# Output stage of a fused attention, expert and feed-forward kernel: groups of 3, 4, 4, 4 and 3 row blocks, written out, in place of six groups of 3 in a loop

## The edit

The number of groups falls from six to five: the first and the last keep three blocks, the three between them have four, so that their up products have 512 moving columns. All five are written out, with no loop. The gathered rows have three buffers in place of two, and the running maximum lies in a tile that the stages before used (`d.rows`), since it is 512 wide now. The waits count blocks by the groups' start positions.

```diff
-G = 3
+G = 4
...
+    d.sizes = [3, 4, 4, 4, 3]
+    d.starts = [sum(d.sizes[:g]) for g in range(len(d.sizes))]
...
-        yg = [d.yg, sb("y_gathered1", [P, G, DM])]
+        yg = [d.yg, sb("y_gathered1", [P, G, DM]), sb("y_gathered2", [P, G, DM])]
+        yg = [yg[g] for g in (0, 1, 2, 1, 0)]
...
-        m = sb("max_so_far", [P, 2, GW])
+        m = d.rows
...
-        def groups(eng, step):
-
-            step(0, 0, False, first=True)
-            step(1, 1, False)
-            with eng.Fori(1, NG // 2 - 1) as i:
-                for p in range(2):
-                    step(i * 2 + p, p, False)
-            step(NG - 2, 0, False)
-            step(NG - 1, 1, True)
+        def width(g):
+            return d.sizes[g] * P
+
+        def groups(step):
+            for g in range(NG):
+                step(g, g % 2, g == NG - 1, first=g == 0)
...
                 if g >= 2:
-                    count(pool, xT_done, G * (g - 1))
-                gather_group(nc, d, yg[g % 2], g)
+                    count(pool, xT_done, d.starts[g - 1])
+                gather_group(nc, d, yg[g], g)
...
-                for i in range(G):
-                    count(pe, out_copied, g * G + max(i - 1, 0))
+                for i in range(d.sizes[g]):
+                    count(pe, out_copied, d.starts[g] + max(i - 1, 0))
                     rows = slice(i * P, (i + 1) * P)
-                    products(psD[:, (p * G + i) % 2, :],
+                    products(psD[:, i % 2, :],
...
-                        products(psU[:, (p * U + 3 * f + w) % 4, 0:GW],
-                                 [(*weight(f, w, c), xh[:, p, c, :], xl[:, p, c, :]) for c in range(KD)]
+                        products(psU[:, (p * U + 3 * f + w) % 4, 0:width(g)],
+                                 [(*weight(f, w, c), xh[:, p, c, 0:width(g)], xl[:, p, c, 0:width(g)])
+                                  for c in range(KD)]
                                  ).then_inc(up_done, 1)
                     if f == 0 and not first:
                         down(g - 1, 1 - p)
-                    if 1 <= f <= G and not last:
+                    if not last and 1 <= f <= d.sizes[g + 1]:
                         turn(g + 1, 1 - p, f - 1)
```

More of the change, by code:

```diff
@@ L67, in build @@
     d.NT = d.N // P + d.E - 1
+    d.sizes = [3, 4, 4, 4, 3]
+    d.starts = [sum(d.sizes[:g]) for g in range(len(d.sizes))]
+    assert sum(d.sizes) == d.N // P and max(d.sizes) == G
     d.F2 = wf.shape[1] // (4 * d.KD)
@@ L144, in build @@
         d.wa_l = keep("wa_low", [P, d.KA, d.FC], F32R)
-        d.yg = keep("y_gathered0", [P, G, d.DM])
+        d.yg = keep("y_gathered0", [P, d.sizes[0], d.DM])
         d.y = keep("y", [P, 2, d.DM])
@@ L1220, in gather_group @@
 def gather_group(nc, d, yg, g):
-    for i in range(G):
-        t = g * G + i
+    for i in range(d.sizes[g]):
+        t = d.starts[g] + i
         nc.gpsimd.indirect_dma_start(yg[:, i, :], None, d.ys_dram,
@@ L1540, in output @@
     K2 = F2 // P
-    NG = N // (G * P)
+    NG = len(d.sizes)
     GW = G * P
@@ L1574, in out_runs @@
             return [(slice(0, TAIL), tail(2 * i)), (slice(TAIL, P), tail(2 * i + 1))]
-        def groups(eng, step):
-            step(0, 0, False, first=True)
-            step(1, 1, False)
-            with eng.Fori(1, NG // 2 - 1) as i:
-                for p in range(2):
-                    step(i * 2 + p, p, False)
-            step(NG - 2, 0, False)
-            step(NG - 1, 1, True)
+        def width(g):
[3 more added lines that the diff above has]
+                step(g, g % 2, g == NG - 1, first=g == 0)
         def count(eng, signal, n):
-            if not (isinstance(n, int) and n == 0):
+            if n:
                 eng.wait_ge(signal, n + 1)
@@ L1628, in x_high @@
             def x_high(g, p, i):
-                count(act, xT_done, g * G + i + 1)
-                if not (isinstance(g, int) and g < 2):
+                count(act, xT_done, d.starts[g] + i + 1)
+                if g >= 2:
                     count(act, up_done, (g - 1) * U)
@@ L1636, in out_copies @@
             def out_copies(g, p):
[L1637 to L1643, removed]
+                for i in range(d.sizes[g]):
+                    n = d.starts[g] + i
+                    count(act, down_done, n + 1)
+                    count(act, out_stored[n % 2], n // 2 * 16)
+                    nc.scalar.activation(o[:, n % 2, :], psD[:, i % 2, :], ACT.Copy,
+                                         scale=d.gate[:, n:n + 1]).then_inc(out_copied, 1)
             def step(g, p, last, first=False):
@@ L1649, in step @@
                         count(act, h_lo, g * K2 + (f - 1))
-                    nc.scalar.activation(m[:, f % 2, :], psU[:, (p * U + 3 * f) % 4, 0:GW], ACT.Copy
+                    nc.scalar.activation(m[:, f % 2, 0:width(g)], psU[:, (p * U + 3 * f) % 4, 0:width(g)], ACT.Copy
                                          ).then_inc(first_copied, 1)
@@ L1655, in step @@
                     count(act, max2_done, g * K2 + f + 1)
-                    nc.scalar.activation(hh[:, f, :], m[:, f % 2, :], ACT.Copy).then_inc(h_hi, 1)
+                    nc.scalar.activation(hh[:, f, 0:width(g)], m[:, f % 2, 0:width(g)], ACT.Copy).then_inc(h_hi, 1)
                     if first:
@@ L1660, in step @@
                                              ).then_inc(piece_high, 1)
-                    if 1 <= f <= G and not last:
+                    if not last and 1 <= f <= d.sizes[g + 1]:
                         x_high(g + 1, 1 - p, f - 1)
-            for i in range(G):
+            for i in range(d.sizes[0]):
                 x_high(0, 0, i)
-            groups(act, step)
-            out_copies(NG - 1, 1)
+            groups(step)
+            out_copies(NG - 1, (NG - 1) % 2)
         def vector(dve):
             def x_low(g, p, i):
-                count(dve, x_hi, g * G + i + 1)
+                count(dve, x_hi, d.starts[g] + i + 1)
                 at = slice(i * P, (i + 1) * P)
@@ L1677, in step @@
                 for f in range(K2):
-                    s = m[:, f % 2, :]
+                    s = m[:, f % 2, 0:width(g)]
                     count(dve, first_copied, g * K2 + f + 1)
                     count(dve, up_done, g * U + 3 * f + 2)
-                    nc.vector.tensor_tensor(s, psU[:, (p * U + 3 * f + 1) % 4, 0:GW], s, ALU.max
+                    nc.vector.tensor_tensor(s, psU[:, (p * U + 3 * f + 1) % 4, 0:width(g)], s, ALU.max
                                             ).then_inc(max1_done, 1)
@@ L1684, in step @@
                     count(dve, up_done, g * U + 3 * f + 3)
-                    nc.vector.tensor_tensor(s, psU[:, (p * U + 3 * f + 2) % 4, 0:GW], s, ALU.max
+                    nc.vector.tensor_tensor(s, psU[:, (p * U + 3 * f + 2) % 4, 0:width(g)], s, ALU.max
                                             ).then_inc(max2_done, 1)
                     count(dve, h_hi, g * K2 + f + 1)
-                    nc.vector.tensor_tensor(hl[:, f, :], s, hh[:, f, :].bitcast(F32), ALU.subtract
+                    nc.vector.tensor_tensor(hl[:, f, 0:width(g)], s, hh[:, f, 0:width(g)].bitcast(F32), ALU.subtract
                                             ).then_inc(h_lo, 1)
@@ L1694, in step @@
                                                 ).then_inc(piece_low, 1)
-                    if 1 <= f <= G and not last:
+                    if not last and 1 <= f <= d.sizes[g + 1]:
                         x_low(g + 1, 1 - p, f - 1)
-            for i in range(G):
+            for i in range(d.sizes[0]):
                 x_low(0, 0, i)
-            groups(dve, step)
+            groups(step)
         def tensor(pe):
             def turn(g, p, i):
-                pe.wait_ge(d.gathered[p][i], (g // 2) * 16 + 16)
-                count(pe, x_lo, g * G + max(i - 1, 0))
+                pe.wait_ge(d.gathered[p][i], 16 * sum(d.sizes[k] > i for k in range(p, g + 1, 2)))
+                count(pe, x_lo, d.starts[g] + max(i - 1, 0))
                 for c in range(KD):
-                    last = nc.tensor.transpose(psX[:, i % 2, c * P:(c + 1) * P], yg[p][:, i, c * P:(c + 1) * P],
+                    last = nc.tensor.transpose(psX[:, i % 2, c * P:(c + 1) * P], yg[g][:, i, c * P:(c + 1) * P],
                                                d.ident[:, :])
@@ L1722, in down @@
             def down(g, p):
-                last = isinstance(g, int) and g == NG - 1
+                last = g == NG - 1
                 if not last:
                     count(pe, h_lo, g * K2 + K2)
-                if isinstance(g, int) and g == 0:
+                if g == 0:
                     pe.wait_ge(piece_low, K2)
-                for i in range(G):
-                    count(pe, out_copied, g * G + max(i - 1, 0))
+                for i in range(d.sizes[g]):
+                    count(pe, out_copied, d.starts[g] + max(i - 1, 0))
                     rows = slice(i * P, (i + 1) * P)
-                    products(psD[:, (p * G + i) % 2, :],
```

(7 more changed lines are left out.)

## What the kernel has to compute

```python
def reference(q, k, v, f, moe_..., moe2_w1, moe2_w2, moe2_w3, moe2_w_out):
    attn = _attn_ref(q, k, v, f)                  # (4, 8, 576, 64)
    x = attn.transpose(0, 2, 1, 3).reshape(2304, 512)
    x = _moe_ref(x, ...)                          # 8 experts, 512 -> 1024 -> 512, times a gate
    h = np.maximum(np.maximum(x @ w1, x @ w2), x @ w3)    # w1, w2, w3: 512 x 768
    return h @ w_out                              # w_out: 768 x 512
```

## Baseline

| part of the profile | number |
| --- | --- |
| TensorE matmul, busy | 861.0 us, 98% of the span |
| TensorE's share of the chain that ended last | 94% |
| output stage, 600 to 840 us: TensorE busy | 240.00 us of 240 |
| same: VectorE busy, ScalarE busy | 58.12 us, 46.41 us |
| granted TensorE clock, 600 to 840 us | 1.00 |
| mean time in the records of an up matmul, 384 columns | 334 to 338 ns |
| mean time in the records of a down matmul, 512 columns | 389 to 390 ns |
| VectorE maximum, 128 x 384 | 557 to 558 ns |
| ScalarE copy of an up product, 128 x 384 | 490 ns |
| ScalarE copy of a down product, 128 x 512 | 690 ns |

### One profiled run, no edit

The page is one execution under the profiler, slowest core; times in us unless marked ns, Lnnn a source line. Parts: engine busy times, 40 slices in busy tenths (PEclk is TensorE's granted clock), DMA queues, the critical chain, the costliest instruction groups (busy, mean ns, idle before and its releaser), DMA issues.

```text
span 878.9 us, 16950 instructions
## 1 busy us (share of the span) xinstructions
PE 861.0 (98%) x5129; PEld 780.6 (89%) x5130; DVE 418.2 (48%) x925; ACT 353.1 (40%) x684; POOL 268.9 (31%) x277
## 2 busy tenths in 40 slices
PE   8999999999889999999999999999999999999998
PEld 7999999999768888888888888799999999999997
DVE  5777777778867644718974000145131312213121
ACT  4666666676745344334433443233211212121111
POOL 4433333544265554546554433301010100000000
PEclk8999999999999999999999999999999999999999
DMA  6556557874465634536664110333010100000001
GB/s 170 139 150 164 152 149 193 242 205 121 131 239 162 209 107 168 155 120 226 208 194 160 36 48 25 104 101 108 37 37 37 27 22 25 1 36 1 37 1 37
DMA packets 53272, 98.44 MB, mean 112 GB/s; under 512 B 23721, under 2 KB 27177, under 8 KB 53233
## 3 DMA queue, kind: packets, MB, share of 16 engines
q1 hardware_dynamic: 46336, 80.36, 31.0%
q0 software_dynamic: 3440, 11.27, 4.3%
q10 hardware_dynamic: 3456, 6.29, 1.9%
HBM read 79.67 MB, written 18.24 MB: 111 GB/s over the span
## 4 chain that ended last, share of the span: by engine, by line
PE 94%; DMA 2%; DVE 1%; ACT 1%; issue 1%; POOL 0%; SPq 0%; ACTq 0%; DVEq 0%
PE m_psY L1465 16%; PE m_psH L1465 15%; PE o_psU L1717 9%; PE o_psU L1719 9%; PE o_psU L1718 9%; PE psO L900 7%; PE psT L878 5%; PE psS L855 3%; PE o_psD L1719 3%; PE o_psD L1718 3%; PE o_psD L1717 3%; PE psS L856 2%; PE psO L895 2%; PE m_psT L1492 2%; PE psT L910 2%; DMA rows<-x_dram,token_at 1%
## 5 line engine op out<-in xcount | busy, mean ns | idle before, releaser
L1465 PE MATMUL m_psH<-wexp,m_x_high 128*128 x400 | 103.7, 401 | 1.1 <-ACT m_x_high L1401 1.0
L1360 POOL TENSOR_TENSOR m_h_low<-hT,m_h_high 128x512 fp32r<-128x512 f32 x48 | 78.7, 1662 | 76.2 <-ACT hT L1413 76.1
L1465 PE MATMUL m_psY<-wexp,m_h_high 128*128 x400 | 99.8, 402 | 0.9 <-ACT m_h_high L1412 0.9
L746 ACT ACTIVATE prob<-negs,rowmin 128x128 f32<-128x128 f32 (+2 forms) x144 | 83.4, 580 | 40.3 <-DVE rowmin L579 21.7
L1717 PE MATMUL o_psU<-x_high,wb_high 128*128 128x384 f32 x288 | 97.5, 339 | 0.0
L1719 PE MATMUL o_psU<-x_high,wb_low 128*128 128x384 f32 x288 | 96.3, 334 | 0.0
L1718 PE MATMUL o_psU<-x_low,wb_high 128*128 128x384 f32 x288 | 96.2, 334 | 0.0
L994 DVE TENSOR_TENSOR wexp<-raw,wexp 128x1024 fp32r<-128x1024 f32 x60 | 92.0, 1537 | 1.9
L1465 PEld LDWEIGHTS m_psY<-wexp,m_h_high 128*128 128x128 f32 x400 | 73.6, 189 | 17.4 <-issue 1.2
L1465 PEld LDWEIGHTS m_psH<-wexp,m_x_high 128*128 128x128 f32 x400 | 73.4, 188 | 17.2 <-issue 1.5
L1298 DVE CAST wexp<-raw 128x1024 fp32r<-128x1024 f32 x56 | 53.1, 949 | 67.4 <-PE m_psY L1465 65.8
(11 more groups left out here) (204 smaller groups left out, 1822.0 us busy)
## 6 DMA issues: line engine op xcount, KB each, us to landing
raw<-in_w SPq DMA_DIRECT2D x64, 512.0 KB, 4.8
qk_raw<-in_qk SPq DMA_DIRECT2D x64, 288.0 KB, 4.2
ys_dram<-y ACTq DMA_DIRECT2D x24, 256.0 KB, 2.0
vT_sb<-in_vT SPq DMA_DIRECT2D x16, 288.0 KB, 3.8
raw<-in_wf SPq DMA_DIRECT2D x6, 768.0 KB, 4.6
v_sb<-in_v SPq DMA_DIRECT2D x32, 128.0 KB, 2.6
out_rows_dram<-out_rows SPq DMA_DIRECT2D x16, 256.0 KB, 2.0
x_dram<-xall SPq DMA_DIRECT2D x3, 768.0 KB, 5.6
```

The lines of the kernel that those rows point to most:

```text
L746: nc.scalar.activation(prob[b][:, 0:keys_of[b]], negs[b][:, :], ACT.Exp, bias=rowmin[b][:, :], scale=-1.0).then_inc(exp_done, 1)
L1360: nc.gpsimd.tensor_tensor(hl[:, half, :], hT[:, half, :], hh[:, half, :].bitcast(F32), ALU.subtract).then_inc(h_lo, 1)
L1465: return nc.tensor.matmul(out, rows[:, c, :], cols, start=start, stop=stop)
```

## Expected

TensorE, never idle in the output stage, was taken to set the end by its matmuls' number and spacing. 864 x 0.1735 = 149.9 us becomes 648 x 0.2275 = 147.4 us, 2.5 us less: 877.5 us, range 876.6 to 879.0 us.

## On the chip

The edit hardly moved the run time (-0.39%).

The changed kernel takes 877.83 us in the median of 8 runs (877.09 to 880.12), against 880.45 us of the kernel before in the median of 8 (879.72 to 884.19). The ratio is 0.9961 with a 95% interval of 0.9948 to 0.9974: faster by 0.39%, or 3.4 us with 2.3 to 4.6 us as its interval; the two medians are 2.6 us apart.

A forecast was written before the change was run, and what follows sets the result against it.

The forecast's parts named there:

- TensorE is never idle in the output stage: Output stage: only the number of TensorE's matmuls and the distance between their starts set the end.
- the fixed part of 216 matmuls: Middle blocks' up products: 864 matmuls of 384 columns become 648 of 512, saving 2.5 us (0.9 to 3.1 us).
- a side step, on when the gathers come: Gathers of the second and third group come earlier and closer together while the first group's weight pieces still load.
- The price of a 512-column up matmul: Distance between matmul starts at 512 columns, read from the down products: 0.2275 us, against 0.1735 us at 384.
- fixed part of about 13 ns: Each matmul: a third more columns costs 31% more, not 33%, so about 13 ns do not depend on columns.
- That the loop brought nothing: Output stage: writing out the loop gains nothing, since a step takes 51.09 us both written out and around the loop.
- That the longer copies and maxima stay hidden: Copies and maxima of 512 columns take 0.5 to 0.7 us against 2.7 us for twelve matmuls; nothing should reach TensorE.
- The strongest way to the other side: First two steps: gathers delay weight pieces, or a copy is late; TensorE waits some 4 us, giving about 881.5 us.

## Afterwards

### Why the prediction was right

The prediction held that TensorE is never idle in the output stage, and that the change saves nothing but the fixed part of 216 matmuls, since 864 of 384 columns become 648 of 512. That part of it was right; a side step, on when the gathers come, was not. It gave 2.5 us less and 877.5 us, in 876.6 to 879.0 us. Measured were 877.83 us, 2.6 us between the medians, and 2.68 us in the stage by the two traces. The main cause of the gain is the number of up matmuls, each of which costs, with its weight load, about 13 ns beside its columns. With every 512-column matmul made as two of 256, in the same groups, the stage took 8.1 us more for 648 matmuls more, 12.5 ns each; and 216 times 12.5 ns is 2.7 us, the gain. With nine groups of two blocks a step took 34.97 us, which its matmuls and transposes fill, with nothing left for the group itself.

- **The price of a 512-column up matmul was taken from the down products**, which have the same width and the same three kinds of product but other operands. They gave 0.2275 us. A step with four blocks (from the first transposes of one group to those of the next) took 67.20 us; less 72 down matmuls at 0.2275 us and 16 transposes at 0.11 us, 49.06 us are left for 216 up matmuls, 0.2271 us each. The loan was good to 0.4 ns, and 648 x 0.4 ns = 0.26 us is about the difference between the 2.5 us forecast and the 2.68 us found. The "fixed part of about 13 ns" does not follow from the number that the sum used: 0.1735 us at 384 and 0.2275 us at 512 columns give 11.5 ns, and 216 times that is the 2.5 us; with 0.2266 us, the distance of the later down products, it would be 14.2 ns. So the 13 ns that it stated, close to what was measured, is not what its sum went by.
- **The cost is linear in the columns.** The three widths had distances of 0.1200 us (256), 0.1735 us (384) and 0.2267 us (512). From 256 to 512 columns it grows by 0.1067 us, 0.417 ns a column, which is one column per cycle at the granted clock of 1.00, the 2.4 GHz level. At that rate the columns alone take 0.1067, 0.1600 and 0.2133 us, so 13.3, 13.5 and 13.4 ns are left. The Trainium skill, "TensorE: Matmul & The Clock Gate", section "Back-to-back issue gap", gives the columns at 2.4 GHz plus about 2.5 ns for an isolated matmul; by that figure 216 matmuls less would save an estimated 0.5 us. The traces agree with the form and not with the size: here, where every matmul has its own weight load, 13 ns are measured, and the measurement decides. The same section's sustained spacing of about 131 ns at 512 columns, for a stream of weight loads and matmuls, is not seen here either; it was 227 ns.
- **That the loop brought nothing** was read from equal steps of 51.09 us inside and outside it, and held. With six groups of three, written out, and with the new buffers, the kernel took 880.58 us beside 880.2 us, ratio 1.0 (0.9986 to 1.0014), and the stage took 305.43 us in the traces of both.
- **That the longer copies and maxima stay hidden** held: they take 599 and 692 ns where twelve matmuls take 2.7 us, and TensorE's idle time from 575 to 872 us is zero.
- **The strongest way to the other side** was that the gathers of the second and third group come earlier and closer together and delay the weight pieces, or that a copy is late, until TensorE waits for some 4 us. Once the up matmuls ran, TensorE did not wait at all, and the step on the gathers was wrong: they came neither earlier nor closer together. These are GpSimd's gathers in the kernel before (start us, us, what):

```profile
564.79 0.94 POOL L1224 DMA_INDIRECT y_gathered<-ys_dram,token_pos  x1 [11.69 <-PE m_psY L1465]
...
571.04 0.94 POOL L1224 DMA_INDIRECT y_gathered<-ys_dram,token_pos  x1 [0.30 <-issue]
596.26 0.94 POOL L1224 DMA_INDIRECT y_gathered<-ys_dram,token_pos  x1 [24.28 <-PE o_psX L1708]
```

  And in the kernel after:

```profile
566.90 0.95 POOL L1227 DMA_INDIRECT y_gathered<-ys_dram,token_pos  x1 [11.67 <-PE m_psY L1468]
...
575.63 0.94 POOL L1227 DMA_INDIRECT y_gathered<-ys_dram,token_pos  x1 [0.30 <-issue]
605.08 0.94 POOL L1227 DMA_INDIRECT y_gathered<-ys_dram,token_pos  x1 [28.51 <-PE o_psX L1707]
```

  The first up matmul stands at 569.46 us before and at 571.57 us after. So in both kernels the gathers of these two groups begin 4.67 us ahead of it and start 1.25 us apart. There are only eight of them in place of six, and the gathers for the fourth group begin later, 33.5 us behind the first up matmul and not 26.8. The two more fell into a time without a weight piece under way: the next piece was issued 10.9 us behind the first up matmul in either kernel and took 4.3 us to land in either, and TensorE stayed busy. A wait for a weight piece was seen with nine groups of two blocks: 36 up matmuls take 4.3 us there and not 6.2 us, and in the first step TensorE waited for 0.44 us.

The ratio puts the gain at 3.4 us (2.3 to 4.6), the two traces at 2.7 us, and the medians at 2.6 us, or 2.4 us with the 880.2 us that the kernel before took in the median of 20 runs. These lie inside the interval, and no trace here shows where more than the 2.7 us would come from.

### What to carry to other kernels

Where TensorE has no idle time, read a matmul's cost from the distance between starts and not from its recorded time (390 ns in the record, 227 ns in the stream), and find the fixed part by comparing two widths that the kernel already has. The difference is small beside the distances, so take them from long even stretches: 0.9 ns in one of them, 0.2275 us for 0.2266 us, moved the fixed part from 14.2 to 11.5 ns here. The gain of wider moving operands is then the number of matmuls saved times that part: here 13 ns, which is 8% at 384 columns and 6% at 512, so that only a stage with many hundreds of matmuls moves a total of 880 us by a few tenths of a per cent. Regrouping is free only while the engines that evict and the loads of the first step keep up; groups of two blocks were the first to wait for such a load here, for 0.44 us.

### What the runs showed of the hardware

The fixed part is the same, 13.3 to 13.5 ns, at 256, 384 and 512 columns of float32r with a weight load ahead of each matmul. The weight load takes 188 ns in its record beside matmuls of 384 and 512 columns and 192 ns beside those of 256. Even at 256 columns, where a matmul starts every 120 ns, it adds nothing beyond the same 13 ns. What the 13 ns are made of, and whether they shrink where several matmuls share one weight load, was not tried.

In two places at 512 columns the first matmuls behind others of another kind or width were a little farther apart than those behind them. In the chain of the kernel after, behind the transposes:

```profile
707.31 0.24 PE o_psU L1716
...
708.71 0.23 PE o_psU L1716
...
715.28 0.23 PE o_psU L1718
```

The first six distances are 0.233 us each (1.40 us), and the 29 behind them 0.2266 us (6.57 us); the last down products of the kernel before did the same, with about 0.230 us over the first 15 and 0.2266 us over the rest. Six times 7 ns are 0.04 us at the first of these places. Why it is so stays open.
